# Second half of a token-mixing stage: x is added on VectorE instead of being turned into PSUM by TensorE

**Profile.** The page is one execution under the profiler, slowest core; times in us unless marked ns, Lnnn a source line. Parts: engine busy times, 40 slices in busy tenths (PEclk is TensorE's granted clock), DMA queues, the critical chain, the costliest instruction groups (busy, mean ns, idle before and its releaser), DMA issues.

```text
span 463.6 us, 6915 instructions
## 1 busy us (share of the span) xinstructions
PE 458.2 (99%) x2639; PEld 397.0 (86%) x2639; DVE 185.6 (40%) x493; ACT 157.2 (34%) x408; POOL 120.3 (26%) x141
## 2 busy tenths in 40 slices
PE   7999999999999999999999999999999999999997
PEld 5888888899888888888888888888999998899986
DVE  7789875256311113411114211327881155114220
ACT  6888986266111111211112111224612213412112
POOL 7546977233322222300003100003660003300000
PEclk9999999999999999999999999999999999999999
DMA  8757861135111210000000000203000100100012
GB/s 295 302 203 260 335 208 61 47 115 183 45 45 50 62 49 23 0 1 0 1 0 0 1 0 1 68 0 127 1 1 0 69 0 1 68 1 0 1 43 94
DMA packets 14338, 32.05 MB, mean 69 GB/s; under 512 B 1632, under 2 KB 3936, under 8 KB 14304
## 3 DMA queue, kind: packets, MB, share of 16 engines
q1 hardware_dynamic: 14016, 31.33, 19.6%
q10 hardware_dynamic: 288, 0.26, 0.2%
HBM read 28.44 MB, written 3.15 MB: 68 GB/s over the span
## 4 chain that ended last, share of the span: by engine, by line
PE 96%; DMA 2%; ACT 1%; SPq 1%; issue 0%; DVE 0%; DVEq 0%; ACTq 0%
PE ps L396 26%; PE ps L395 26%; PE ps L394 26%; PE ps L1161 5%; PE ps L1207 4%; PE ps L1176 4%; PE ps L1226 3%; DMA kk<-in_k_pairs 2%; PE ps L1304 1%; ACT prob L659 1%; ACT probT L667 0%; SPq L449 0%; SPq L454 0%; SPq L460 0%; SPq L459 0%
## 5 line engine op out<-in xcount | busy, mean ns | idle before, releaser
L1072 DVE SCALAR_TENSOR_TENSOR R_l<-ps,R_h 128x512 fp32r<-128x512 f32 x36 | 24.9, 691 | 131.9 <-ACT R_h L742 131.9
L742 ACT ACTIVATE R_h<-ps 128x512 fp32r<-128x512 f32 x36 | 21.4, 595 | 131.6 <-PE ps L396 131.6
L615 POOL TENSOR_TENSOR UT_l<-xsum,UT_h 128x512 fp32r<-128x512 f32 x12 | 16.9, 1419 | 132.4 <-ACT UT_h L733 132.4
L659 ACT ACTIVATE prob<-prob,neg_max 128x256 f32<-128x256 f32 (+1 forms) x96 | 45.8, 479 | 7.0 <-DVE neg_max L907 7.0
L394 PE MATMUL ps<-R_h,wc2a 128*128 128x512 f32 x96 | 37.3, 389 | 0.0
L395 PE MATMUL ps<-R_l,wc2a 128*128 128x512 f32 x96 | 37.3, 389 | 0.0
L396 PE MATMUL ps<-R_h,wc2a 128*128 128x512 f32 x96 | 37.3, 389 | 0.0
L907 DVE CUSTOM_DVE_ANT_0 prob<-ps,bias 128x256 f32<-128x256 f32 (+1 forms) x96 | 32.8, 397 | 5.4 <-PE ps L1176 5.4
L396 PE MATMUL ps<-wsp_h,Vn_l 128*128 128x384 f32 x96 | 32.1, 334 | 0.0
L394 PE MATMUL ps<-wsp_h,Vn_h 128*128 128x384 f32 x96 | 32.1, 334 | 0.0
L395 PE MATMUL ps<-wsp_l,Vn_h 128*128 128x384 f32 x96 | 32.1, 334 | 0.0
(11 more groups left out here) (156 smaller groups left out, 1119.0 us busy)
## 6 DMA issues: line engine op xcount, KB each, us to landing
vv<-in_v_pairs SPq DMA_DIRECT2D x8, 704.0 KB, 6.3
kk<-in_k_pairs SPq DMA_DIRECT2D x7, 704.0 KB, 6.2
staged<-in_moe_w_ch SPq DMA_DIRECT2D x19, 256.0 KB, 2.8
out<-out_sb SPq DMA_DIRECT2D x11, 256.0 KB, 2.0
qT<-in_q_pairs SPq DMA_DIRECT2D x7, 384.0 KB, 3.9
staged<-in_moe_w_spatial SPq DMA_DIRECT2D x9, 256.0 KB, 2.7
staged<-in_moe_w_in SPq DMA_DIRECT2D x8, 256.0 KB, 2.6
staged<-in_moe_w_tok SPq DMA_DIRECT2D x6, 256.0 KB, 3.2
```

Source lines behind the costliest of these rows:

```text
L615: pool.tensor_tensor(u, xsum[:, i % 2, :], UT[0][:, d, bass.ds(c * CH, CH)].bitcast(F32), ALU.subtract).then_inc(x2_lo, 1)
L659: act.activation(p, p, ACT.Exp, bias=neg_max[:, i % 2, u, h:h + 1], scale=-1.0, accum_out=den[:, n % 2, j, u, h:h + 1]).then_inc(probs_rea ...
L742: act.activation(R[0][:, f % 3, :], ps[:, 4 + f % 4, :], ACT.Relu).then_inc(ring_hi, 1)
L1072: dve.scalar_tensor_tensor(out=R[1][:, f % 3, :], in0=ps[:, 4 + f % 4, :], scalar=0.0, in1=R[0][:, f % 3, :].bitcast(F32), op0=ALU.max, op ...
```

**Timings so far.**

| | before |
|---|---|
| median of 3 runs | 465.89 us |
| profiled execution: time / span | 465.69 us / 463.6 us |
| granted TensorE clock, mean | 0.999 of full speed |
| PE busy | 458.2 us (99%) |
| DVE / ACT / POOL busy | 185.6 / 157.2 / 120.3 us (40 / 34 / 26%) |
| chain that ended last | PE 96%, DMA 2%, ACT 1% |
| HBM read / written | 28.44 / 3.15 MB |

**Computes.**

```python
# 1. attention, 8 heads of 64; keys: the first 8 and the last 96
a = exp(q @ k.T / 8 + bias - max);  x = (a / (sum(a) + 1e-9)) @ v      # x: (2, 768, 512)
# 2. token and channel mixing
h  = relu(x.T @ w_tok1) @ w_tok2          # over the 768 tokens, 768 -> 256 -> 768
u  = x + h.T
x  = u + relu(u @ w_ch1) @ w_ch2          # 512 -> 1536 -> 512
# 3. gated mixing
h  = relu(x @ w_in);  u, v = halves of h  # 512 -> 2 * 512
v  = w_spatial @ layernorm(v) + b_spatial
out = (u * v) @ w_out
```

**Modification.**

- The 48 turns of `X32` in the 16 blocks and `X32` itself go. The unscaled product of attention is kept as `xT` (channels on partitions), which ScalarE now copies out of PSUM in place of `oT`; where two batches of one copy belong to different pairs of heads the copy is two instructions. `turn_back`, `write_x` and `split_batch` stay; `write_x` fills a ring `xq` of six.
- `xT` needs the reciprocals along its free axis. They are turned by TensorE once per example (one transpose inside attention at batch 15, one behind it), copied by ScalarE, written to DRAM and read back by four broadcasting DMAs of 384 KB per example (`send_recips`). GpSimd multiplies the first example's four 128x768 parts of `xT` between the splits of the batches 18 to 21; VectorE the second example's four, behind the second result of `token`.
- In each of the 16 blocks VectorE adds the bank and `xT` into `xs` (four slots), ScalarE makes the high part from `xs`, and the low parts are made by VectorE and GpSimd in turns.
- Early weight pieces fall from 5 to 2 (GpSimd splits three fewer during attention). The other six pieces of the second channel weight are split behind the first two results of `token`, low parts on GpSimd; four pieces of the first channel weight behind the next two; the other eight in the first steps of `hidden`.

The branch for other counts of global and local keys is adapted too; it does not run with these inputs. The core of the diff:

```diff
-        X32 = xr("X32", [P, B * NT, D], F32)
+        xT = xr("xT", [P, HP, B * S], F32)
...
+        xs = region(at_x + 72 * KB)("xs", [P, XS, HALF], F32)
...
-        SLOTS = 6
+        SLOTS, EARLY = 6, 2
...
+        xq = region(at_b + 90 * KB)("xq", [P, XQ, 2, P], F32)
...
+        recip_b = [region(at_b + at * KB)(f"recip_b{b}", [P, HP, S], F32) for b, at in enumerate((60, 0))]
...
+            if s < C2_END:
+                return "act", "pool"
...
+        LOWS_POOL = range(1, 2 * B * DB, 2)
+        LOWS_DVE = 2 * B * DB - len(LOWS_POOL)
+
+        def low_cols(n):
+
+            b, db, half = n // (2 * DB), n // 2 % DB, n % 2
+            return db, slice(b * S + half * HALF, b * S + (half + 1) * HALF)
+
+        SCALE_AFTER = BATCHES - 6
+        RECIPS = HP * 4 * PB
+        RECIP_TURN = BATCHES // B + PB
+        assert RECIP_TURN % PB == 0
+
+        def recip_of(n):
+
...
+        BEHIND_A1 = [range(EARLY_END, EARLY_END + 3), range(EARLY_END + 3, C2_END), (C2_END, C2_END + 1), (C2_END + 2, C2_END + 3)]
+        assert EARLY_END + 6 == C2_END
+        C1_LATE = {f: (C2_END + 4 + 2 * f, C2_END + 5 + 2 * f) for f in range(4)}
+        BEHIND = {f: (C1_END + 2 * f - 8, C1_END + 2 * f - 7) if f < 8 else (C1_END + f,) for f in range(4, FB)}
+        assert C2_END + 12 == C1_END and C1_END + FB == WI_END
...
+            def send_recips(b):
+
+                sp.wait_ge(recip_copied, b + 1)
+                sp.dma_start(recip_rows[b * HP:(b + 1) * HP, :, :].rearrange("n h (t q) -> (n h t) q", q=P),
+                             recip_row[0:RECIPS, :]).then_inc(recip_out, 16)
+                sp.wait_ge(recip_out, 16 * (b + 1))
+                if b == B - 1:
+                    sp.wait_ge(scores_read, 4 * BATCHES)
+                for m in range(2):
+                    for h in range(2):
+                        sp.dma_start(recip_b[b][Dh * h:Dh * (h + 1), 2 * m:2 * m + 2, :],
+                                     recip_rows[b * HP + 2 * m:b * HP + 2 * m + 2, h, :].partition_broadcast(Dh))\
+                            .then_inc(recip_landed[2 * b + m], 16)
...
+                    if n == PAIRS - 1:
+                        send_recips(0)
+                for s in range(EARLY_END, EARLY_END + SLOTS):
+                    load_piece(sp, s)
+                send_recips(1)
...
-                    split_batch(G)
+                    split_batch(G, xq[:, G % XQ, :, :])
                     if G % PB == PB - 1 and G // PB + 1 >= 2:
                         for s in behind_pair(G // PB + 1):
                             first_piece(s)
+                    m = G - SCALE_AFTER
+                    if 0 <= m < HP:
+                        pool.wait_ge(recip_landed[m // 2], 32)
+                        pool.wait_ge(xt_ready, TWINS // B)
+                        pool.tensor_tensor(xT[:, m, 0:S], xT[:, m, 0:S], recip_b[0][:, m, :], ALU.mult).then_inc(x_scaled_pool, 1)
             with pool.Else():
...
+            def low(n):
+                db, cols = low_cols(n)
+                pool.wait_ge(ring_hi, n + 1)
+                pool.tensor_tensor(UT[1][:, db, cols], xs[:, n % XS, :], UT[0][:, db, cols].bitcast(F32),
+                                   ALU.subtract).then_inc(low_pool, 1)
+
+            pool.wait_ge(a1_ready, TB)
+            for s in range(C2_END, C2_END + 4):
+                if by(s)[1] == "pool":
+                    split_lo(pool, s)
+            for n in LOWS_POOL:
+                low(n)
+            pool.wait_ge(a1_ready, B * TB)
+            for s in range(C2_END + 4, C1_END):
                 if by(s)[1] == "pool":
                     split_lo(pool, s)
             pool.wait_ge(ring_ready, 2 * B * DB)
@@ -662,6 +752,8 @@
...
+                if i == RECIP_TURN:
+                    act.activation(recip_row[0:RECIPS, :], ps[0:RECIPS, PT, P:2 * P], ACT.Copy).then_inc(recip_copied, 1)
...
-                wait(act, xt_ready, w)
-                act.activation(oT[:, :, :], ps[:, OT, :].rearrange("p (u k) -> p u k", u=4), ACT.Copy).then_inc(ot_copied, 1)
+                (hp, at), (hp1, at1) = x_cols(2 * w), x_cols(2 * w + 1)
+                if hp == hp1:
+                    last = act.activation(xT[:, hp, at:at + 4 * P], ps[:, OT, :], ACT.Copy)
+                else:
+                    act.activation(xT[:, hp, at:at + 2 * P], ps[:, OT, 0:2 * P], ACT.Copy)
+                    last = act.activation(xT[:, hp1, at1:at1 + 2 * P], ps[:, OT, 2 * P:4 * P], ACT.Copy)
+                last.then_inc(ot_copied, 1)
...
+                act.wait_ge(recip_turned, 1)
+                act.wait_ge(recip_out, 16)
+                act.activation(recip_row[0:RECIPS, :], ps[0:RECIPS, 3, 0:P], ACT.Copy).then_inc(recip_copied, 1)
...
-                if EARLY_END + n < C2_END:
-                    split_hi(act, EARLY_END + n)
+                if n == 0:
+                    act.wait_ge(x_scaled_pool, HP)
+                for s in BEHIND_A1[n]:
+                    split_hi(act, s)
 
             for n in range(B * DB * 2):
                 b, db, half = n // (2 * DB), n // 2 % DB, n % 2
-                act.wait_ge(ring_ready, n + 1)
-                act.activation(UT[0][:, db, b * S + half * HALF:b * S + (half + 1) * HALF],
-                               ps[:, 4 + n % 4, 0:HALF], ACT.Copy).then_inc(ring_hi, 1)
-                if n == 0:
-                    act.wait_ge(a1_ready, B * TB)
-                if C2_END + n < C1_END:
-                    split_hi(act, C2_END + n)
+                act.wait_ge(sum_ready, n + 1)
+                act.activation(UT[0][:, db, b * S + half * HALF:b * S + (half + 1) * HALF], xs[:, n % XS, :], ACT.Copy)\
+                   .then_inc(ring_hi, 1)
...
             def write_x(i):
 
                 n, buf, j, b, hp = place(i)
-                tile = b * NT + 2 * j
                 dve.wait_ge(xt_ready, i // 2 + 1)
+                wait(dve, x_lo, i - XQ + 1)
                 o = i % 2 * 2 * P
-                dve.tensor_tensor(X32[:, tile:tile + 2, hp * P:(hp + 1) * P].rearrange("p t (h d) -> p t h d", h=2),
+                dve.tensor_tensor(xq[:, i % XQ, :, :].rearrange("p t (h d) -> p t h d", h=2),
                                   ps[:, XT, o:o + 2 * P].rearrange("p (t h d) -> p t h d", t=2, h=2),
-                                  recip[:, n % 2, j, :, :].unsqueeze(3).broadcast_to([P, 2, 2, Dh]), ALU.mult)\
-                   .then_inc(x_written, 1)
+                                  recip_of(n)[:, :, j, :].rearrange("p h u -> p u h").unsqueeze(3)
+                                  .broadcast_to([P, 2, 2, Dh]), ALU.mult).then_inc(x_written, 1)
 
             scores(0)
...
+            def scale(n):
+
+                if n % 2 == 0:
+                    dve.wait_ge(recip_landed[B + n // 2], 32)
+                dve.tensor_tensor(xT[:, n, S:2 * S], xT[:, n, S:2 * S], recip_b[1][:, n, :], ALU.mult).then_inc(x_scaled, 1)
...
+                for s in BEHIND_A1[n]:
+                    if by(s)[1] == "dve":
+                        split_lo(dve, s)
+                if n == 1:
+                    with dve.If(fast):
+                        dve.wait_ge(xt_ready, TWINS)
+                        for m in range(HP):
+                            scale(m)
+                        dve.wait_ge(x_scaled, HP)
+
+            def low(n):
+                db, cols = low_cols(n)
+                dve.wait_ge(ring_hi, n + 1)
+                dve.tensor_tensor(UT[1][:, db, cols], xs[:, n % XS, :], UT[0][:, db, cols].bitcast(F32),
+                                  ALU.subtract).then_inc(ring_lo, 1)
 
             for n in range(B * DB * 2):
-                b, db, half = n // (2 * DB), n // 2 % DB, n % 2
-                dve.wait_ge(ring_hi, n + 1)
-                cols = slice(b * S + half * HALF, b * S + (half + 1) * HALF)
-                dve.tensor_tensor(UT[1][:, db, cols], ps[:, 4 + n % 4, 0:HALF], UT[0][:, db, cols].bitcast(F32),
-                                  ALU.subtract).then_inc(ring_lo, 1)
-                if C2_END + n < C1_END and by(C2_END + n)[1] == "dve":
-                    split_lo(dve, C2_END + n)
-            dve.wait_ge(ring_ready, 2 * B * DB)
+                db, cols = low_cols(n)
+                dve.wait_ge(ring_ready, n + 1)
+                if n < 2 * DB:
+                    dve.wait_ge(x_scaled_pool, db + 1)
+                if n - XS in LOWS_POOL:
+                    dve.wait_ge(low_pool, LOWS_POOL.index(n - XS) + 1)
+                elif n >= XS:
+                    dve.wait_ge(ring_lo, sum(1 for r in range(n - XS + 1) if r not in LOWS_POOL))
+                dve.tensor_tensor(xs[:, n % XS, :], ps[:, 4 + n % 4, 0:HALF], xT[:, db, cols], ALU.add).then_inc(sum_ready, 1)
+                if n > 0 and n - 1 not in LOWS_POOL:
+                    low(n - 1)
 
...
+                    for s in C1_LATE.get(f, ()) if c == 0 else ():
+                        if by(s)[1] == "dve":
+                            split_lo(dve, s)
```

(137 more changed lines are left out.)

9 lines of the change are left out of this document (3 added, 6 removed).

**Forecast.** The prediction took TensorE to bound the kernel, on 96% of the chain that ended last. It summed 465.9 - 5.4 (turns removed) + 0.4 (attention) + 1.9 (waiting for GpSimd) = 462.8 us, between 460.5 and 465.6 us.

**After the run.** The kernel now needs 0.55% less time.

| | before | after |
|---|---|---|
| median | 465.78 us (4 runs, 465.27 to 466.55) | 463.44 us (4 runs, 462.79 to 463.96) |
| ratio, 95% interval | | 0.9945 (0.9931 to 0.9960) |
| profiled execution: time / span | 465.69 / 463.6 us | 462.79 / 460.9 us |
| PE busy | 458.2 us | 453.4 us |
| DVE / ACT / POOL busy | 185.6 / 157.2 / 120.3 us | 199.5 / 159.8 / 139.8 us |

A forecast was written before the change was run, and what follows sets the result against it.

The forecast's parts named there:

- the pitch of the matmuls: In the 16 blocks: matmuls follow every 0.175 us, so 1.05 us a block against 1.386; removing the turns saves 5.4 us.
- the last six splits: On GpSimd from batch 18: six splits and four products, 6.9 and 7.4 us, end near 87.6 us; TensorE waits 1.9 us.
- the length of 128x768: GpSimd's product should take about 1.85 us, going on from 0.73 us for 256 and 1.28 us for 512 columns.
- What attention adds: On TensorE in attention: two transposes and a few copies by ScalarE, taken as 0.4 us together.
- the V load has slack: In attention: recip broadcasts should land in time, with three fewer GpSimd weight pieces before them and slack in the V load.
- the additions and low parts in the blocks: On VectorE: an addition of about 0.56 us and every second block a low part, some 0.9 us, under 1.05 us.

**Why the prediction was right, and where it was not.**

The change gave 2.3 us, from 465.78 to 463.44 us (ratio 0.9945, 0.9931 to 0.9960); 462.8 us had been forecast, within 460.5 to 465.6.

**Main cause: TensorE no longer turns x in the 16 blocks.** The forecast took 5.4 us from the pitch of the matmuls (1.386 us a block against 1.05). With the 48 turns alone taken out of the kernel before it took 460.74 us against 465.81, 5.1 us less, and its blocks 16.67 us in place of 22.16. Right. The new places of the weight splits add nothing: the blocks had this length with the splits still where they were.

**About half of it is given back, first by GpSimd.** The second example's half of the first token product, `token(36)`, needs the splits of all 24 batches of attention. The forecast laid the last six splits (0.40 + 0.73 us) and four products of 1.85 us end to end from batch 18, written at 73.15 us, and gave 87.6 us for the last split, 1.9 us behind the start of `token(36)` before. Measured: products of 1.82 to 1.85 us, last split done at 87.62 us, the matmul at 87.67 us where it had been 85.74. The step is right, and the length of 128x768 was well drawn from those of 256 and 512 columns. That the end agrees to 0.02 us is luck: the forecast's own terms, 73.15 + 6.9 + 7.4, make 87.45 us; the row began at 73.49 us and took 14.13 us.

**What attention adds was put too high.** The forecast had 0.4 us for two transposes and the copies, added to the 1.9 us. The traces show 0.1. Their first loads end at different times, so they are counted here from the end of TensorE's wait for K near 12 us, which all of them have (11.64 us before, 11.81 in the change). So counted VectorE writes batch 18 at 61.19 us in the change and at 61.11 before, 0.08 us later; and in the kernel that has both transposes and all copies, but neither GpSimd's products nor the spreading of the first reciprocals, `token(36)` starts 0.11 us later than before (74.21 against 74.10 us).

**V had no slack, but its wait is hidden.** The forecast said that the V load has slack. TensorE waits 0.85 us for the last V, since 1.6 MB of reciprocals go ahead of it in the queue (issue 64.04 us against 60.88). Yet it costs nothing: batch 18 is made ahead of that wait, and GpSimd's row, which runs from batch 18 without a gap, sets the start of `token(36)`. With V issued first and all else equal the kernel took 463.01 us (0.9941, 0.9922 to 0.9959): V's wait went and the wait for GpSimd grew from 0.7 to 1.5 us. Only with GpSimd's products left out does V's wait count: 462.22 us with the reciprocals spread ahead of it, 461.29 us without.

**VectorE's four products were not priced at all.** This is the term that was missing. The forecast counted the additions and low parts in the blocks, 0.9 us a block, and these fit (0.55 us each, 0.83 us a block). But the products stand between VectorE's second and third low part of the result of `token`, ahead of the blocks, and each took 2.05 us, 8.0 us in all, because GpSimd was making low parts at the same time; with GpSimd held back until they were done they took 0.95 us. VectorE came to the blocks at 100.17 us, with TensorE's four banks full, and the blocks took 17.42 us in place of 16.66. With these products left out they took 16.66 us and the kernel 462.31 us, 1.1 us less.

The two engines took turns. In the change a low part of GpSimd's started 0.02 us ahead of the first product: it took 1.29 us, as without the products, and the product 2.08. With GpSimd's own products left out VectorE's first product started 0.02 us ahead of a low part: it took 0.95 us, and the low part 2.07. Apart from these starts, product and low part finish alternately, one of each every 1.97 us; without the other engine a product follows the last after 0.87 us and a low part after 1.25, together 2.12. By these an estimate: in each pair the two overlap for some 0.15 us, and for the rest one waits for the other. The Trainium skill, "SBUF — State Buffer", section "Who interferes with whom", says that a VectorE instruction with two SBUF inputs contends with a GpSimd instruction that reads SBUF. By that rule the trace agrees: both inputs of the product are in SBUF, and the additions of the blocks, which read one input from PSUM, take 0.54 to 0.56 us throughout. The same page, section "Summary: rules for kernel authors", says that the second of the two to issue blocks fully until the first finishes. The two starts that were 0.02 us apart agree with it in either order, and the 1.97 us of a pair against 2.12 almost do.

**Sum by the traces.** Counted from the end of the wait for K, in us:

| kernel | `token(36)` starts | channel stage starts |
|---|---|---|
| before | 74.10 | 104.43 |
| before, without the 48 turns | 74.10 | 98.94 |
| the change | 75.86 | 101.58 |
| the change, without VectorE's products | 75.86 | 100.86 |
| the change, without GpSimd's products | 75.26 | 100.09 |
| and without the first example's spreading | 74.21 | 99.06 |
| the change, V loaded first | 75.90 | 101.61 |

From the kernel before to the change that is -5.49 us for the turns, +0.08 us for attention up to batch 18, +1.68 us for GpSimd's row up to `token(36)`, +0.13 us from there to the blocks, +0.75 us for VectorE's lateness: -2.85 us. The forecast had -5.4 + 1.9 + 0.4 = -3.1. It was near because the main term and GpSimd's row were right; that the 0.3 us which attention did not take and the 0.75 us that were left out have opposite signs is luck.

**What is left open.** The positions give 2.85 us, the two profiled executions 2.9, the medians 2.3. The first loads alone move an execution by up to a microsecond (over all traces the wait for K ends between 11.64 and 12.59 us), so differences below that were read from the positions and not from the medians; that the loads also account for the 0.5 us between 2.85 and 2.3 is not shown, since the other executions left no trace. A kernel in which VectorE's products are moved away from GpSimd's low parts without holding back the staging slots was not tried.

**What to carry to other kernels.**

When work is taken from a saturated engine, lay the new work of each other engine end to end and look where its last link meets the first; delays of the saturated engine that lie inside such a stretch are hidden by it, so take the maximum and do not add. Price an elementwise operation by a row in which the same neighbour was busy, not by its size: the product here cost 0.95 us or 2.05 us, and which of the two it was hung on who had started first. And before holding an engine back to clear another's way, follow what it frees: with GpSimd held back until VectorE's products were done the kernel took 467.93 us, 4.5 us more, since its low parts free the six slots through which the weights are loaded; the loads came late, ScalarE's parts with them, and VectorE, which was to be helped, made its first addition at 103.15 us in place of 100.17.

**What the runs showed of the hardware that I had not expected.**

- A 128x768 fp32 product of two SBUF operands on VectorE took 949 to 957 ns with GpSimd quiet and 2.04 to 2.08 us beside GpSimd's back-to-back 128x512 subtractions; these went from 1.29 to 2.0 us. With starts 0.02 us apart the earlier one kept its own time, whichever engine it was on, and the later one took about 2.1 us.
- In the kernel that held GpSimd back, TensorE stood for 3.5 us (100.3 to 103.75 us). Its granted clock was then 0.50 from 104 to 106 us, which is the lower of its two levels, 1.2 GHz, 0.71 on average from 106 to 108 us, and from 108 us on 1.00, 2.4 GHz. The channel stage began at 117.93 us against 113.39 in the change: 3.0 us by the longer wait, and the other 1.5 us lie in the stretch at the lower clock. The waits of 0.5 and 0.7 us in the change left the clock at 1.00.
